# The first batch of a fused attention and feed-forward kernel: softmax held in PSUM, early weight loads, another order of the first chunks

**Trace summary.** One profiled execution on the slowest core, in us unless ns is written; L12 is line 12 of the kernel. 1 busy time (PEld: TensorE's weight loads), 2 busy tenths in 40 slices (PEclk: granted clock), 3 DMA queues, 4 the chain that ended last, 5 costly groups with the idle time before them and its releaser, 6 DMA issues.

```text
span 1724.0 us, 20982 instructions
## 1 busy us (share of the span) xinstructions
PE 1681.4 (98%) x7568; PEld 1358.6 (79%) x7568; DVE 692.6 (40%) x919; ACT 509.1 (30%) x856; POOL 535.8 (31%) x407
## 2 busy tenths in 40 slices
PE   6699999999999999999999999999999999999998
PEld 4567777787777778778887888888888888888887
DVE  5585747567464756642355321212121212121211
ACT  4333233232322323232344332322232223222221
POOL 5443433434253443522222222222222222222221
PEclk9899999999999999999999999999999999999999
DMA  7364443425243443420123110101010101000000
GB/s 181 89 170 122 99 108 96 118 76 114 88 112 102 96 118 76 126 63 27 43 86 116 49 50 0 49 0 49 0 49 0 48 0 42 7 34 15 24 0 24
DMA packets 139797, 114.96 MB, mean 67 GB/s; under 512 B 86676, under 2 KB 95892, under 8 KB 139764
## 3 DMA queue, kind: packets, MB, share of 16 engines
q1 hardware_dynamic: 136884, 109.28, 23.4%
q10 hardware_dynamic: 2880, 5.24, 1.0%
HBM read 74.65 MB, written 39.85 MB: 66 GB/s over the span
## 4 chain that ended last, share of the span: by engine, by line
PE 47%; issue 33%; POOL 13%; DVE 4%; ACT 2%; DMA 0%; POOLq 0%; SPq 0%; ACTq 0%; DVEq 0%
PE ps_y L588 8%; PE ps_y L589 8%; PE ps_y L590 8%; PE ps_h L588 8%; PE ps_h L590 8%; PE ps_h L589 8%; POOL g_lo L1070 6%; POOL kv_raw L277 5%; DVE g_tmp L993 1%; DVE wout_lo L904 1%; POOL v_sum L277 1%; DVE g_tmp L986 1%; DVE prob L932 0%; ACT g_tmp L794 0%; DVE row_den L927 0%
## 5 line engine op out<-in xcount | busy, mean ns | idle before, releaser
L1070 POOL TENSOR_TENSOR g_lo<-g_tmp,g_hi 128x512 fp32r<-128x512 f32 x288 | 373.6, 1297 | 1135.7 <-ACT g_hi L801 1135.7
L588 PE MATMUL ps_h<-x_hi,win_hi 128*128 128x512 f32 x1144 | 451.5, 395 | 1.9 <-DVE win_lo L904 1.8
L590 PE MATMUL ps_h<-x_hi,win_lo 128*128 128x512 f32 x1144 | 446.0, 390 | 0.0
L589 PE MATMUL ps_h<-x_lo,win_hi 128*128 128x512 f32 x1144 | 445.9, 390 | 0.0
L997 DVE TENSOR_TENSOR g_tmp<-g_tmp,ps_h 128x512 f32<-128x512 f32 x144 | 99.1, 688 | 579.5 <-ACT g_tmp L791 579.5
L588 PEld LDWEIGHTS ps_h<-x_hi,win_hi 128*128 128x128 f32 x1144 | 214.8, 188 | 60.6 <-issue 13.8
L801 ACT ACTIVATE g_hi<-g_tmp 128x512 fp32r<-128x512 f32 x288 | 182.4, 633 | 231.5 <-DVE g_tmp L993 125.8
L590 PEld LDWEIGHTS ps_h<-x_hi,win_lo 128*128 128x128 f32 x1144 | 215.0, 188 | 45.2
L589 PEld LDWEIGHTS ps_h<-x_lo,win_hi 128*128 128x128 f32 x1144 | 215.2, 188 | 43.2
L588 PE MATMUL ps_y<-g_hi,wout_hi 128*128 128x512 f32 x576 | 230.0, 399 | 13.4 <-DVE g_tmp L993 11.6
L589 PE MATMUL ps_y<-g_lo,wout_hi 128*128 128x512 f32 x576 | 226.3, 393 | 0.0
(11 more groups left out here) (105 smaller groups left out, 1238.3 us busy)
## 6 DMA issues: line engine op xcount, KB each, us to landing
p_dram<-x_raw SPq DMA_DIRECT2D x28, 384.0 KB, 2.3
kv_raw<-in_k_dram SPq DMA_DIRECT2D x16, 576.0 KB
y_dram<-y_sb SPq DMA_DIRECT2D x36, 256.0 KB, 2.1
x_raw<-y_dram SPq DMA_DIRECT2D x18, 512.0 KB, 4.4
out_dram<-y_sb SPq DMA_DIRECT2D x36, 256.0 KB, 2.1
kv_raw<-in_v_dram SPq DMA_DIRECT2D x15, 576.0 KB
x_raw<-x_dram SPq DMA_DIRECT2D x16, 512.0 KB, 4.2
q_pair<-in_q_dram SPq DMA_DIRECT2D x120, 64.0 KB, 5.0
```

The source lines that it names most:

```text
L588: mm(dst, w_h, a_h, start=first, stop=False)
L589: mm(dst, w_h, a_l, start=False, stop=False)
L590: return mm(dst, w_l, a_h, start=False, stop=last)
L1070: nc.gpsimd.tensor_tensor(g_lo[:, s % G_BUFS, :], g_tmp[:, s % T_BUFS, :], g_hi[:, s % G_BUFS, :].bitcast(F32), ALU.subtract).then_inc(g_l ...
```

**Old kernel.**

| what | value |
| --- | --- |
| median of 3 runs | 1724.82 us |
| lowest and highest | 1724.23 and 1727.0 us |
| the profiled execution's own time | 1725.77 us |
| its span | 1724.0 us |
| TensorE (PE) busy | 1681.4 us, 98% |
| VectorE (DVE) busy | 692.6 us, 40% |
| ScalarE (ACT) busy | 509.1 us, 30% |
| GpSimd (POOL) busy | 535.8 us, 31% |
| mean traffic of the DMA engines | 67 GB/s |

**Computes.**

```python
# q, k, v: (8 batches, 8 heads, 576 tokens, 64)
k_p = k.reshape(B, H, 72, 8, D).mean(axis=3)      # 8 keys pooled into one: 72 keys
v_p = v.reshape(B, H, 72, 8, D).mean(axis=3)
scores = q @ k_p.T / 8
attn = exp(scores - max) / (sum(exp(scores - max)) + 1e-9)
x = attn @ v_p                                     # as 4608 tokens x 512

h = x @ w_in                                       # 512 -> 2048
g = where(h >= 1, h, where(h <= -1, 0, (h + 1)**2 / 4))
x = g @ w_out                                      # 2048 -> 512

h = x @ w_in2                                      # second layer
out = (h * sigmoid(h)) @ w_out2
```

**Change tried.** The first batch's scores stay in PSUM through the subtraction, the exponential and the sum, and only the normalised probabilities are written to SBUF; scores of two pairs lie in different banks. Its keys are pooled by one reduction on VectorE instead of three additions, and so are the second batch's keys, which GpSimd pooled before; GpSimd pools the keys of pair 2. Ten weight pieces more have a landing place of their own, which lies over `wout_hi` before that is filled. The gates of chunks 2 and 3 use `y_sb` in place of `g_tmp`, and h chunks 4 and 5 come ahead of outputs 0 to 3. GpSimd and VectorE share the low parts of weights by a table over the block. TensorE does twenty transposes at the start whose results nothing reads.

```diff
-RING = 7
+X_BUFS = 2
+LATE = 6
...
+        with ExitStack() as early:
+            early_q23 = early.enter_context(nc.sbuf_tensor("early_q23", [P, 2, d_model], F32))
+            second_k = early.enter_context(nc.sbuf_tensor("second_k", [keys, 4, POOL * dim], F32))
+            w_early = early.enter_context(nc.sbuf_tensor("w_early", [P, FC - LATE, d_model], F32))
...
-        early_qT = [ps_a[:, 1, :], ps_h[:, 1, :], ps_y[:, 3, :], ps_h[:, 0, :]]
-        early_o = [ps_h[:, 1, :], ps_a[:, 0, :], ps_y[:, 0, :], ps_y[:, 1, :]]
+        early_qT = ps_y[:, 3, :]
+        early_s = [ps_y, ps_h, ps_y, ps_y]
+        early_o = [ps_h[:, 0, :], ps_h[:, 1, :], ps_h[:, 0, :], ps_y[:, 0, :]]
+        def scores_in(banks, rows):
+            return banks[0:rows, 0:2, 0:4 * keys].rearrange("p g (c k) -> p g c k", k=keys)
...
-        ORDER = [0, 1, 2, 3, 8, 9, 10, 11, 4, 5, 6, 7] + list(range(12, W_PIECES))
+        ORDER = [0, 1, 2, 3, 8, 9, 10, 11, 4, 5, 6, 7, 12, 13, 16, 17, 18, 19, 14, 15, 20, 21,
+                 24, 25, 26, 27, 22, 23, 28, 29, 30, 31]
         PLACE = [ORDER.index(i) for i in range(W_PIECES)]
-        POOL_PIECES = 8
...
+        def gate_place(B, s):
+            if isinstance(B, int) and B == 0 and T_BUFS <= s < AHEAD:
+                return y_sb[:, s - T_BUFS, :]
+            return g_tmp[:, s % T_BUFS, :]
...
-        LANDS = list(range(RING)) + [n % (RING - 2) for n in range(20)]
+        LANDS = list(range(15)) + [0, 1, 2, 3, 4, 14, 13, 12, 11, 0, 1, 2, 13, 14, 0, 1, 2]
         LANDS += [n % W_BUFS for n in range(2 * W_PIECES - len(LANDS))]
...
+            if slot < W_BUFS:
+                place = w_raw[:, slot, :]
+            elif slot < W_BUFS + X_BUFS:
+                place = x_raw[:, slot - W_BUFS, :]
+            else:
+                place = w_early[:, slot - W_BUFS - X_BUFS, :]
             return place, w_landed[slot], 16 * (len(same) + 1), same[-1] if same else -1
...
             load_early(3, 1)
-            for n in range(2, 5):
+            for n in range(2, 6):
                 load_weight(sp, n)
+            load_kv(k, 1, 0)
+            load_q_tail(0)
+            for n in range(6, 8):
+                load_weight(sp, n)
+            load_kv(k, 1, 1, second_k, second_k_landed)
             sp.sem_inc(y_stored[0], 16)
             sp.sem_inc(y_stored[1], 16)
-            load_q_tail(0)
-            sp.wait_ge(qT_made, 3)
-            load_weight(sp, 5)
-            sp.wait_ge(qT_made, 4)
-            load_weight(sp, 6)
-            load_kv(k, 1, 0)
+            for n in range(8, 15):
+                load_weight(sp, n)
+            sp.wait_ge(qT_made, 2)
             load_q(1, 0)
-            for n in range(7, FIRST_LOADS + 3):
+            load_q(1, 1)
+            for n in range(15, 18):
                 load_weight(sp, n)
-            load_q(1, 1)
             sp.wait_ge(kv_added, 3)
-            load_kv(k, 1, 1)
-            sp.wait_ge(kv_added, 6)
             load_kv(v, 1, 0)
...
+            def first_place(k):
+                for slot in first_slot(k):
+                    attention_slot(0, slot, UNITS)
             def first_block():
-                attention_slot(0, 0, UNITS)
-                hidden(0, AHEAD, 0)
-                output(0, 0, 0, 0)
-                output(0, 1, 0, 0)
-                hidden(0, AHEAD + 1, 0)
-                attention_slot(0, 2, UNITS)
-                output(0, 2, 0, 0)
-                attention_slot(0, 5, UNITS)
-                output(0, 3, 0, 0)
-                attention_slot(0, 7, UNITS)
+                first_place(0)
+                for s in range(AHEAD, AHEAD + 2):
+                    hidden(0, s, 0)
+                    first_place(s - AHEAD + 1)
+                for s in range(AHEAD):
+                    output(0, s, 0, 0)
+                    first_place(s + 3)
                 for s in range(AHEAD + 2, FC):
...
+                nc.tensor.transpose(first_bank[i % 2][:, 0:P], ident[:], ident[:])
             for c in range(2):
                 first_keys(c)
                 first_queries(c)
                 first_scores(c)
-            for c in range(PAIRS):
-                first_probs(c)
...
-                if c + 2 < PAIRS:
-                    first_keys(c + 2)
-                    first_queries(c + 2)
-                first_values(c)
-                if c + 2 < PAIRS:
-                    first_scores(c + 2)
-                if c >= 1:
-                    first_hidden(c - 1)
-            first_hidden(PAIRS - 1)
+            first_keys(2)
+            first_queries(2)
+            first_probs(0)
+            first_scores(2)
+            first_values(0)
+            first_probs(1)
+            first_keys(3)
+            first_queries(3)
+            first_values(1)
+            first_scores(3)
+            first_probs(2)
+            first_hidden(0, (2, 3))
+            first_values(2)
+            first_hidden(0, (1,))
+            first_probs(3)
+            first_hidden(1, (2, 3, 1))
+            first_values(3)
+            for c in range(2):
+                first_hidden(c, (0,))
+            for c in range(2, KC):
+                first_hidden(c, range(AHEAD))
             first_block()
             with pe.Fori(1, batches - 1) as b:
...
-            def over_keys(row, rows):
-                return row[0:rows].unsqueeze(2).broadcast_to([rows, 2 * TILES, keys])
-            def take(banks, done, rows, to=prob):
+            def take(banks, done, rows, held):
                 dve.wait_ge(scores_made, done)
-                place = banks[0:rows, 0:2, 0:4 * keys].rearrange("p g (c k) -> p g c k", k=keys)
+                place = scores_in(banks, rows)
                 most = row_max[0:rows].rearrange("p (g c) -> p g c", g=2)
                 nc.vector.tensor_reduce(most, place, AXIS_X, ALU.max).then_inc(max_made, 1)
                 dve.wait_ge(max_made, done)
-                nc.vector.tensor_tensor(to[0:rows].rearrange("p (g c) k -> p g c k", g=2)[:, :, :, 0:keys],
-                                        place, most.unsqueeze(3).broadcast_to([rows, 2, 4, keys]),
+                nc.vector.tensor_tensor(held, place, most.unsqueeze(3).broadcast_to([rows, 2, 4, keys]),
                                         ALU.subtract).then_inc(scores_taken, 1)
-            def normalise(done, rows, to=prob):
+            def normalise(held, done, rows, to, row_sum, row_den):
                 dve.wait_ge(exp_made, done)
-                used = to[0:rows, :, 0:keys]
-                nc.vector.tensor_reduce(row_sum[0:rows], used, AXIS_X, ALU.add).then_inc(sum_made, 1)
+                nc.vector.tensor_reduce(row_sum[0:rows].rearrange("p (g c) -> p g c", g=2), held,
+                                        AXIS_X, ALU.add).then_inc(sum_made, 1)
                 dve.wait_ge(sum_made, done)
                 nc.vector.tensor_scalar(row_den[0:rows], row_sum[0:rows], 1e-9, float(POOL), ALU.add,
                                         ALU.mult).then_inc(den_made, 1)
                 dve.wait_ge(den_made, done)
                 nc.vector.reciprocal(row_inv[0:rows], row_den[0:rows]).then_inc(inv_made, 1)
                 dve.wait_ge(inv_made, done)
-                nc.vector.tensor_tensor(used, used, over_keys(row_inv, rows), ALU.mult
+                over_keys = row_inv[0:rows].rearrange("p (g c) -> p g c", g=2).unsqueeze(3)
+                nc.vector.tensor_tensor(probs_in(to, rows), held,
+                                        over_keys.broadcast_to([rows, 2, 4, keys]), ALU.mult
                                         ).then_inc(prob_made, 1)
             def turn_probs(b, u):
...
+                if isinstance(B, int) and B == 0 and s < AHEAD + T_BUFS:
+                    if s >= AHEAD:
+                        dve.wait_ge(g_lo_done, s - AHEAD + 1)
+                elif s >= T_BUFS:
                     dve.wait_ge(g_lo_done, B * FC + (s - 1))
-                t = g_tmp[:, s % T_BUFS, :]
+                t = gate_place(B, s)
                 nc.vector.tensor_scalar(t, bank_of(B, s), -1.0, 1.0, ALU.max, ALU.min
                                         ).then_inc(ramp_done, 1)
...
                                           ).then_inc(y_copied_dve, 1)
-            def one_block(B, layer, units=0, loads=lambda s: (), more=True):
-                for s in range(FC):
+            def first_gates():
+                for s in (0, 2):
+                    gate_begin(0, s)
+                    gate_begin(0, s + 1)
+                    gate_end(0, s, 0)
+                    gate_end(0, s + 1, 0)
+                attention_slot(0, 0, UNITS)
+                gate_begin(0, 4)
+                split_some(4)
+                attention_slot(0, 2, UNITS)
+                gate_end(0, 4, 0)
+                attention_slot(0, 1, UNITS)
+                gate_begin(0, 5)
+                gate_end(0, 5, 0)
+                attention_slot(0, 5, UNITS)
+                split_some(5)
+                attention_slot(0, 6, UNITS)
...
```

(144 more changed lines are left out.)

181 lines of the change are left out of this document (109 added, 72 removed).

**After the run.** Faster: a run takes 1.8% less time than it did.

| | before | after |
| --- | --- | --- |
| median | 1725.32 us (4 runs) | 1694.44 us (4 runs) |
| lowest and highest | 1724.23 and 1727.0 us | 1693.73 and 1696.08 us |
| the profiled execution's own time | 1725.77 us | 1694.82 us |
| its span | 1724.0 us | 1693.0 us |

The ratio is 0.9822, with a 95% interval of 0.9804 to 0.9839: 30.9 us faster, where 16.5 were forecast.

The account below looks back on a forecast made before the run. The prediction took TensorE to bound the kernel and summed 13 us back between 50 and 80 us and 3.5 us at the start to 16.5 us, so 1708.3 us; it predicted 1708 us, range 1700 to 1717.

Parts of the forecast that it names:

- the sum of 13 + 3.5 = 16.5 us: Whole kernel: 13 us back between 50 and 80 us plus 3.5 us at the start, giving 1708.3 us.
- Its first term: First block, 50 to 80 us: 13 of 16.8 lost us expected back, part of it as clock.
- TensorE sets the end and that a gain in the first 200 us stays: Whole kernel: TensorE bounds it, 6,817 matmuls in 1,524 us from 200 us on, so earlier gains should stay.
- 13 us of the 16.8 lost between 50 and 80 us would come back: TensorE, 50 to 80 us: 59 instructions worth 13.2 us, clock 0.74, 14.4 us idle; 11.6 us waiting for gates.
- h chunks 4 and 5, 24 matmuls or 5.4 us, come in front of the wait: TensorE, first block: 24 matmuls, 5.4 us, placed ahead of the wait for the gates of chunks 2 and 3.
- the gates queued behind two `g_tmp` buffers held by GpSimd: VectorE, chunks 2 and 3: gates wait for buffers that come free only after GpSimd's 1.30 us g_lo.
- the start would give 3.5 us, with the twenty unread transposes changing little: First 50 us: two score sets in flight give about 3.5 us; transposes, about 5.3 us, end near the keys' 6.1 us.
- the sum needs no term behind the first 200 us: Behind 200 us: rate of 0.224 us per matmul, no gain counted there; the sum holds only 13 and 3.5 us.
- The way to the other side: Early loads and GpSimd splits delay keys, values, second quarter's split: 13 us become 18 lost, about 1730 us; slower: 0.04.

**Why the prediction was right in direction and wrong in size.**

The main cause of the 30.9 us: before, VectorE put weight splits and pieces of softmax between the gates of the first four h chunks, so that the fourth gate ended at 64.0 us, though its chunk was done at 45.2 us; TensorE stood idle for it, and its granted clock fell behind that. In the changed kernel the four gates come first and end at 44.5 us, and TensorE has h chunks 4 and 5 to do meanwhile, where it had chunk 4 alone. The stretch from the end of the fourth h chunk to the end of the fifth output shrank from 45.1 to 25.6 us, 19.5 us of the 30.9. With VectorE's and TensorE's old orders put back in the changed kernel it took 1710.0 us in place of 1694.4: these two orders are worth 15.6 us. VectorE's order put back alone cost 10.0 us; TensorE's alone 3.7 us by the medians, inside the uncertainty.

The forecast was 1708 us, 1700 to 1717, and it measured 1694.4. The step that failed is the sum of 13 + 3.5 = 16.5 us. Its first term, what the first block gives back, was too small and rested on a wrong reason for the late gates: it measured 19.5 us. It had no term for the batches of the loop and the change of layer, where the lead grew by another 4.5 us. The start gave 5.8 us in place of 3.5.

- That TensorE sets the end and that a gain in the first 200 us stays: right. The lead was 26.5 us at 259 us, and nothing was lost behind it.
- That 13 us of the 16.8 lost between 50 and 80 us would come back, since the wait for the gates would go: right that it goes, too small in size. The stretch gave 19.5 us. The loss had been counted by the mean rate far behind, 0.224 us for one instruction; the changed kernel passes the instructions of this very stretch in 26 us for 135, or 0.193 us each. By that rate the 59 instructions between 50 and 80 us are worth 11.4 us and not 13.2, and 18.6 us were lost there and not 16.8; about 1 us more was lost between 80 and 90 us. Then a quarter of the loss was held back without a stated reason, while in fact nearly all of it came back: no gate wait over 0.3 us, and a granted clock of 1.00. In the kernel before the clock was 0.51 from 54 to 68 us, the lower of its two levels, 1.2 GHz, within and behind an idle stretch of 7.1 us.
- That h chunks 4 and 5, 24 matmuls or 5.4 us, come in front of the wait: half of it. Chunk 4 stood in front of output 0 before as well; chunk 5 alone is new there, 12 matmuls or 2.8 us.
- That the gates queued behind two `g_tmp` buffers held by GpSimd: wrong. GpSimd was done with them at 48.5 and 53.0 us, the gates that need them began at 55.8 and 62.0 us, each right behind a weight split on VectorE itself. The wait named the gate, and the reason was the order of instructions ahead of it on its own engine. The gates' own places were not taken away alone. In the changed kernel GpSimd's first two `g_lo` end at 44.1 us, and gates 2 and 3 begin at 41.3 and 42.0 us, so without places of their own they would come some 2 us later, by an estimate from these times. The matmuls that need them began at 47.9 and 48.5 us, over 3 us after the fourth gate had ended, so that delay would have had room.
- That the start would give 3.5 us, with the twenty unread transposes changing little: it gave 5.8 us. The transposes end before the keys come, as forecast; what was left out is that the first scores and query transposes behind them then take 1.25 and 0.60 us in place of 2.29 and 1.00. Without the transposes the first probabilities are transposed 1.6 us later. The whole kernel then took 1697.6 us, 3.2 us more by the medians and inside the uncertainty. What is left of the 5.8 us fits the two sets of scores in flight, which was not tried alone.
- That the sum needs no term behind the first 200 us: wrong. The table of pieces holds for every batch, and it moves the query transposes one slot ahead. The kernel before with that alone was 3.3 us faster. The lead grows by 0.53 us in each of five batches, 2.7 us, and by 1.8 us at the change to the second layer. There the kernel before had a granted clock of 0.66 from 930 to 935 us behind a wait of 1.8 us, and the changed one 1.00 in the matching stretch behind a wait of 1.0 us; by an estimate from these numbers the clock is worth up to 0.34 x 5 = 1.7 us. Whether the change brings that is open: the profiled execution without the unread transposes had 0.3 of these 1.8 us.
- Two smaller amounts that the sum did not have: the rest of the first block gave 3.2 us, and the second block took back 2.1, where a copy waited 6.75 us in place of 3.50 for the store before it.
- The way to the other side, weights and keys delayed by the early loads, did not come: TensorE waited for no low part of a weight. The 1730 us given for it do not follow from their own terms either: 18 us lost in place of 13 won, beside 3.5 us won at the start, would be 1739 us. With the loads held back as with seven places the kernel took 1698.1 us, 3.7 us more by the medians and inside the uncertainty, so the ten places are worth a few us at most.

What stays open: of the 30.9 us, 15.6 are the two orders, 3.3 the query slot and up to 3.2 the transposes, 1.6 by the trace. The other 9 to 10 us were not isolated; up to 3.7 of them may be the landing places. These parts were each measured by themselves and need not add up. Part of the rest is argued from the traces: with the old orders in the changed kernel the fourth gate still came 4.0 us sooner after its chunk than before. The two weight splits that took 2.33 and 2.14 us beside GpSimd's pooling take 0.69 and 0.67 without it, 3.1 us less between the gates, so moving the pooling of the next keys to VectorE (two reductions of 3.9 us, which hold up the first gate by 1.4 us at most) seems to have shortened VectorE's own gate chain. The pooling was not put back alone.

The changed kernel still has a wait of the same kind, of 2.0 us up to 67.2 us: two weight splits of 2.33 and 4.27 us on VectorE, from 55.6 us on, and a piece of softmax stand ahead of the gate of h chunk 6, which begins at 65.3 us, though the chunk was done at 61.4 us, and behind that gate ScalarE comes to the copy for which TensorE waits.

**What to carry to other kernels.**

When a bottleneck engine waits for an instruction of another, look at what that other engine did just before it: a split or a piece of softmax placed between two short instructions of the critical chain can cost its whole length, and an idle stretch of the bottleneck can be paid a second time by a lower granted clock. Put the chain first, and the fillers behind it. Before claiming that a change acts in one place only, look whether its tables are read by the loop too: half a microsecond per pass is found by comparing the same mark in every pass.

**What the runs showed of the hardware.**

The subtraction of a 128x512 weight on VectorE took 0.64 to 0.69 us while GpSimd was idle, and 2.33 and 2.14 us while GpSimd added or subtracted in SBUF. The Trainium skill, "SBUF — State Buffer", section "SBUF: two separate sides", says that VectorE with two SBUF inputs and a GpSimd instruction that reads SBUF contend for a common pair of ports: whichever starts first holds it for the whole instruction, and the other waits. The trace agrees in the main: the split that began at 46.67 us, within a GpSimd instruction of 46.47 to 47.20 us, ended at 49.0 us, 0.55 us behind the GpSimd instruction of 47.16 to 48.45 us. So it also let one pass that was recorded as starting later than itself. With both old orders put back a split of 0.67 us on VectorE fell between two `g_lo` of GpSimd, and there GpSimd took longer, 3.31 us for the two in place of 2.55.

TensorE's first 20 transposes took 4.53 us and the four query transposes behind them 1.06 us, while the granted clock of the first 10 us stands at 1.00 in the profile; the same four took 0.60 us from 9.45 us on. So the slow first instructions are seen in their durations alone: the first eight score matmuls took 2.29 us in the kernel without the unread transposes, and 2.26 us at 78 us in the kernel before, where the granted clock was 0.51. They last until 7.6 us in the changed kernel and until about 11.7 us without the unread transposes. The end varies: in three of the four other profiled executions with these transposes the query transposes took 0.60 us from 6.6 to 6.9 us on. These three are also the ones in which the granted clock fell to 0.50 from 17 to 19 us, behind a wait of 2.3 to 2.6 us, and in them h chunks 0 to 3 were done 1.3 to 1.5 us later.

One reduction over 72x2048 fp32 elements took 3.86 us on VectorE, in place of 4.20 and 0.73 us for the three additions on GpSimd.
